# First head of an attention placed by engines, its scores waiting for fewer bits

### Which function is being tuned?

```python
B, H, S, D = 2, 8, 768, 64          # 16 heads; proj is 64 x 6
q_bits = einsum(q, proj) > 0; k_bits = einsum(k, proj) > 0
mask = (bucket of q_bits) == (bucket of k_bits)        # 6 bits, 64 buckets
scores = where(mask, q @ k.T / 8, -1e9)
attn = softmax(scores) @ v                             # per head
x = attn as 1536 x 512
h = x @ w_in;  x = (s * relu(h)**2 + b) @ w_out        # 512 -> 2048 -> 512
h = x @ w_in2; x = (h * relu6(h + 3) / 6) @ w_out2
```

### What does the change do?

In head 0 nothing is moved by DMA any more: ScalarE writes two more pieces (the high part of k across partitions, then the low part of q), and GpSimd one (the low part of k). GpSimd's scaling of q into `y_qk` comes behind the low parts. The first matmul of scores waits for two pieces of bits, the second half of the keys for the third, and the fourth tile for the fourth. The second head's rows are loaded as soon as the first head's are there, and its moves come ahead of the loads of the heads after it. The counts for the waits of later heads are adapted.

```diff
--- before.py
+++ after.py
@@ -142,7 +142,8 @@
         consts_done, cols_done, proj_step = sem("consts_done"), sem("cols_done"), sem("proj_step")
         proj_blank, signs_done, rows_done, table_loaded = sem("proj_blank"), sem("signs_done"), sem("rows_done"), sem("table_loaded")
         scaled, hi_done, lo_done = sem("scaled"), sem("hi_done"), sem("lo_done")
-        first_hi, first_lo, first_parts, first_bits = sem("first_hi"), sem("first_lo"), sem("first_parts"), sem("first_bits")
+        first_hi, first_lo, first_bits = sem("first_hi"), sem("first_lo"), sem("first_bits")
+        first_parts, pool_parts = sem("first_parts"), sem("pool_parts")
         z_ready, bits_done = sem("z_ready"), sem("bits_done")
         parts_placed, bits_placed = sems(2, "parts_placed"), sems(2, "bits_placed")
         scores_ready, max_done, exp_done = sem("scores_ready"), sem("max_done"), sem("exp_done")
@@ -180,9 +181,8 @@
             return slice(k * TOK + batch * SEQ, k * TOK + (batch + 1) * SEQ)
 
 
-
         def all_placed(h):
-            return (h // 2 + 1) * 96 - (0 if h % 2 else 48)
+            return (h // 2 + h % 2) * 96
 
         def all_bits_placed(h):
             return (h // 2 + h % 2) * 64
@@ -212,7 +212,8 @@
         def _(sp):
             def load_raw(h):
                 if h == 2:
-                    sp.wait_ge(first_parts, 3)
+                    sp.wait_ge(first_parts, 4)
+                    sp.wait_ge(pool_parts, 1)
                     sp.wait_ge(first_lo, 2)
                 if h >= 3:
                     sp.wait_ge(lo_done, h - 2)
@@ -238,17 +239,6 @@
                 sp.dma_start(words(y[bottom, 0]), words(low[top])).then_inc(placed, 16)
                 sp.dma_start(words(y[top, 1]), words(low[bottom])).then_inc(placed, 16)
 
-            def place_first():
-                x, y, placed = x_qk[0], y_qk[0], parts_placed[0]
-                top, bottom = slice(0, HD), slice(HD, P)
-                sp.wait_ge(first_hi, 1)
-                sp.wait_ge(hi_done, 1)
-                sp.dma_start(words(x[top, 1]), words(hi[0][bottom])).then_inc(placed, 16)
-                load_raw(1)
-                sp.wait_ge(first_lo, 2)
-                sp.dma_start(words(y[bottom, 0]), words(lo[0][top])).then_inc(placed, 16)
-                sp.dma_start(words(y[top, 1]), words(lo[0][bottom])).then_inc(placed, 16)
-
             def place_bits(h):
                 x, placed, rows = x_qk[h % 2], bits_placed[h % 2], slice(HD, XR)
                 sp.wait_ge(bits_done, h)
@@ -307,18 +297,21 @@
                     sp.dma_start(out[blk, m], result[:, m]).then_inc(stored, 16)
 
             load_raw(0)
-            place_first()
+            sp.wait_ge(raw_loaded[0], 16)
+            load_raw(1)
             load_v(0)
             sp.dma_start(s_col[:], s.partition_broadcast(P)).then_inc(sb_loaded, 16)
             sp.dma_start(b_col[:], b.partition_broadcast(P)).then_inc(sb_loaded, 16)
             load_raw(2)
             for h in range(NH):
+                if h == 0:
+                    place(1)
                 if h + 3 < NH:
                     load_raw(h + 3)
                 if h + 1 < NH:
                     load_v(h + 1)
-                    place(h + 1)
-                if h + 1 < NH:
+                    if h:
+                        place(h + 1)
                     place_bits(h + 1)
                 if h >= 2:
                     bring_together(h - 2)
@@ -356,18 +349,22 @@
 
             def split_high(h):
                 pool.wait_ge(scaled, h)
-                if h >= 2:
+                if h == 2:
+                    pool.wait_ge(first_parts, 4)
+                    pool.wait_ge(first_lo, 2)
+                    pool.wait_ge(z_ready, 2)
+                if h >= 3:
                     pool.wait_ge(parts_placed[h % 2], all_placed(h - 2))
                     pool.wait_ge(z_ready, h)
-                    if h == 2:
-                        pool.wait_ge(first_lo, 2)
-                    else:
-                        pool.wait_ge(lo_done, h - 2)
+                    pool.wait_ge(lo_done, h - 2)
                 g.tensor_copy(hi[h % 2][:], raw[h % 2][:]).then_inc(hi_done, 1)
 
             def split_low(h):
                 pool.wait_ge(hi_done, h + 1)
-                if h >= 2:
+                if h == 2:
+                    pool.wait_ge(first_parts, 4)
+                    pool.wait_ge(z_ready, 2)
+                if h >= 3:
                     pool.wait_ge(parts_placed[h % 2], all_placed(h - 2))
                     pool.wait_ge(z_ready, h)
                 g.tensor_tensor(lo[h % 2][:], raw[h % 2][:], words(hi[h % 2][:]), ALU.subtract).then_inc(lo_done, 1)
@@ -455,10 +452,15 @@
             later = slice(HALF, SEQ)
             pool.wait_ge(raw_loaded[0], 16)
             g.tensor_scalar(hi[0][:, later], raw[0][:, later], q_scale[:], 1.0, ALU.mult, ALU.mult).then_inc(hi_done, 1)
-            g.tensor_scalar(y_qk[0][0:HD, 0], raw[0][0:HD], q_scale[0:HD], 1.0, ALU.mult, ALU.mult
-                            ).then_inc(first_parts, 1)
             g.memset(words(pt_hi[:, :, P:BW]), 1.0).then_inc(ones_done, 1)
             g.memset(words(pt_lo[:, :, P:BW]), 0.0).then_inc(ones_done, 1)
+            pool.wait_ge(first_lo, 2)
+            g.tensor_scalar(y_qk[0][0:HD, 0], raw[0][0:HD], q_scale[0:HD], 1.0, ALU.mult, ALU.mult
+                            ).then_inc(pool_parts, 1)
+
+            pool.wait_ge(pool_parts, 1)
+            g.tensor_scalar(y_qk[0][0:HD, 1], words(lo[0][HD:P]), 1.0, 1.0, ALU.mult, ALU.mult).then_inc(pool_parts, 1)
+            pool.wait_ge(pool_parts, 2)
             scale_queries(1)
             split_high(1)
             split_low(1)
@@ -613,6 +615,9 @@
             sc.activation(hi[0][:, 0:HALF], raw[0][:, 0:HALF], ACT.Copy, scale=q_scale[:]).then_inc(first_hi, 1)
             sc.activation(x_qk[0][0:HD, 0], raw[0][0:HD], ACT.Copy, scale=q_scale[0:HD]).then_inc(first_parts, 1)
             sc.activation(y_qk[0][HD:P, 1], raw[0][HD:P], ACT.Copy).then_inc(first_parts, 1)
+            sc.activation(x_qk[0][0:HD, 1], raw[0][HD:P], ACT.Copy).then_inc(first_parts, 1)
+            act.wait_ge(first_lo, 2)
+            sc.activation(y_qk[0][HD:P, 0], words(lo[0][0:HD]), ACT.Copy).then_inc(first_parts, 1)
             for i in range(NU + LAG):
                 h, t = divmod(i, QT)
                 if t == 2 and h:
@@ -810,18 +815,22 @@
 
             def scores(u):
                 h, t = divmod(u, QT)
-                if t == 0:
+                if t == 0 and h:
                     pe.wait_ge(parts_placed[h % 2], all_placed(h))
-                    if h:
-                        pe.wait_ge(bits_placed[h % 2], all_bits_placed(h))
-                    else:
-                        pe.wait_ge(first_parts, 3)
-                        pe.wait_ge(first_bits, 4)
+                    pe.wait_ge(bits_placed[h % 2], all_bits_placed(h))
+                if u == 0:
+                    pe.wait_ge(first_parts, 4)
+                    pe.wait_ge(pool_parts, 2)
+                    pe.wait_ge(first_bits, 2)
+                if u == QT // 2:
+                    pe.wait_ge(first_bits, 4)
                 if u >= 2:
                     pe.wait_ge(exp_done, u - 1)
                 x, y, queries = x_qk[h % 2], y_qk[h % 2], slice(t * P, (t + 1) * P)
                 for c in range(2):
                     keys = slice(c * HALF, (c + 1) * HALF)
+                    if (u, c) == (0, 1):
+                        pe.wait_ge(first_bits, 3)
                     mm(scores_at(u)[:, c], x[:, 0, queries], x[:, 1, keys], start=True, stop=False)
                     m = mm(scores_at(u)[:, c], y[:, 0, queries], y[:, 1, keys], start=False, stop=True)
                 m.then_inc(scores_ready, 1)
```

### Where does the old version spend its time?

The page is one execution under the profiler, slowest core; times in us unless marked ns, Lnnn a source line. Parts: engine busy times, 40 slices in busy tenths (PEclk is TensorE's granted clock), DMA queues, the critical chain, the costliest instruction groups (busy, mean ns, idle before and its releaser), DMA issues.

```text
span 761.5 us, 10764 instructions
## 1 busy us (share of the span) xinstructions
PE 748.1 (98%) x3744; PEld 647.5 (85%) x3744; DVE 354.9 (47%) x508; ACT 425.6 (56%) x784; POOL 416.7 (55%) x385
## 2 busy tenths in 40 slices
PE   5999999999999999999999999999999999999998
PEld 4999999999988888888888888888888888888886
DVE  5888888888884443342324232332222222232222
ACT  3778888888785444454445444454444444444443
POOL 6338679668755686645454545454545454545452
PEclk9999999999999999999999999999999999999999
DMA  6476877877842543232323333323234323342321
GB/s 188 130 194 163 209 179 176 207 177 191 208 106 73 146 116 111 88 107 85 109 92 95 99 102 87 107 90 105 93 102 139 111 87 108 91 158 92 102 70 55
DMA packets 51061, 94.20 MB, mean 124 GB/s; under 512 B 11440, under 2 KB 14464, under 8 KB 51008
## 3 DMA queue, kind: packets, MB, share of 16 engines
q1 hardware_dynamic: 50848, 93.52, 43.8%
q10 hardware_dynamic: 160, 0.01, 0.0%
HBM read 66.07 MB, written 3.24 MB: 91 GB/s over the span
## 4 chain that ended last, share of the span: by engine, by line
PE 97%; DVE 1%; ACT 0%; DMA 0%; issue 0%; ACTq 0%; DVEq 0%
PE ring L873 34%; PE out_acc L856 9%; PE trans L837 9%; PE ring L895 9%; PE trans L895 9%; PE ring L897 8%; PE trans L897 8%; PE ring L825 4%; PE ring L826 4%; PE out_acc L807 2%; DVE neg_max L668 0%; DVE x_qk L720 0%; DMA proj_raw<-in_proj 0%; PE out_acc L792 0%; DVE pt_lo L678 0%
## 5 line engine op out<-in xcount | busy, mean ns | idle before, releaser
L443 POOL TENSOR_TENSOR wo_lo<-w_raw,wo_hi 128x512 fp32r<-128x512 f32 x96 | 126.1, 1313 | 254.4 <-ACT wo_hi L571 254.3
L873 PE MATMUL ring<-x_hi,wi_hi 128*128 128x512 f32 x384 | 149.5, 389 | 0.0
L873 PE MATMUL ring<-x_lo,wi_hi 128*128 128x512 f32 x384 | 149.4, 389 | 0.0
L873 PE MATMUL ring<-x_hi,wi_lo 128*128 128x512 f32 x384 | 149.4, 389 | 0.0
L578 ACT ACTIVATE act_raw<-ring 128x512 f32<-128x512 f32 x96 | 57.4, 598 | 134.7 <-PE ring L873 134.7
L438 POOL TENSOR_TENSOR wi_lo<-w_raw,wi_hi 128x512 fp32r<-128x512 f32 x96 | 124.3, 1295 | 3.5 <-ACT wi_hi L565 3.5
L745 DVE SCALAR_TENSOR_TENSOR act_raw<-act_raw,ring 128x512 f32<-128x512 f32 x48 | 33.0, 688 | 156.3 <-ACT act_raw L578 156.3
L742 DVE SCALAR_TENSOR_TENSOR act_raw<-act_raw,s_col 128x512 f32<-128x512 f32 x48 | 44.7, 930 | 131.3 <-ACT act_raw L578 131.3
L668 DVE TENSOR_REDUCE neg_max<-ring 128x1 f32<-128x768 f32 x96 | 91.5, 953 | 24.3 <-PE ring L826 22.0
L535 ACT ACTIVATE probs<-ring,neg_max 128x768 f32<-128x768 f32 x96 | 87.2, 909 | 26.3 <-DVE neg_max L668 26.3
L678 DVE TENSOR_TENSOR pt_lo<-trans,pt_hi 128x512 fp32r<-128x512 f32 x144 | 94.6, 685 | 13.0 <-ACT pt_hi L543 11.8
(11 more groups left out here) (115 smaller groups left out, 1319.5 us busy)
## 6 DMA issues: line engine op xcount, KB each, us to landing
w_raw<-in_w_in SPq DMA_DIRECT2D x96, 256.0 KB, 2.7
w_raw<-in_w_out SPq DMA_DIRECT2D x96, 256.0 KB, 2.5
raw<-in_qk SPq DMA_DIRECT2D x16, 384.0 KB, 3.5
inv_rows<-inv_dram SPq DMA_DIRECT2D x16, 384.0 KB, 4.4
y_qk<-lo SPq DMA_DIRECT2D x16, 192.0 KB, 4.6
v_raw<-in_v SPq DMA_DIRECT2D x16, 192.0 KB, 3.4
x_qk<-act_hi SPq DMA_DIRECT2D x16, 192.0 KB, 4.1
y_qk<-act_hi SPq DMA_DIRECT2D x16, 192.0 KB, 4.6
```

Of the source, the lines that this page charges most:

```text
L443: g.tensor_tensor(wo_lo[u % 2][:], w_raw[:, (2 * u + 1) % RW], words(wo_hi[u % 2][:]), ALU.subtract).then_inc(wo_lo_done, 1)
L873: m = mm(hid[u % 2], a[u % 2][:, w], c[:, x], start=n == 0, stop=n == 3 * KT - 1)
```

### How long did it take before?

| | before |
|---|---|
| time, median of 3 runs | 764.12 us (763.86 to 765.07) |
| the profiled execution's own time | 763.27 us |
| its span | 761.5 us |
| TensorE matmul busy | 748.1 us (98%) |
| TensorE weight load | 647.5 us (85%) |
| VectorE / ScalarE / GpSimd busy | 354.9 / 425.6 / 416.7 us |
| TensorE idle until its first matmul | 6.3 us |
| TensorE idle until the first scores, after the hash | 1.9 us |

### What happened to the run time?

The edit hardly moved the run time (-0.32%).

The kernel after takes 761.38 us (median of 7 runs, 760.75 to 762.10), the kernel before in the same comparison 763.86 us (763.61 to 765.07). The ratio is 0.9968 with a 95% interval of 0.9957 to 0.9979, so the gain is 2.5 us, between 1.6 and 3.3. The profiled execution of after took 762.10 us, the longest of its seven, with a span of 760.4 us. The spans of the two profiles, 761.5 and 760.4 us, show only 1.1 us of it.

A forecast was written before the change was run, and what follows sets the result against it. The prediction took TensorE, busy all the time from 25 us on, to bound the kernel. 764.12 - 2.2 (sooner first scores) - 0.4 (sooner clock rise) = 761.5 us, range 760.0 to 762.8 us.

The forecast's parts named there:

- the two main terms: Before head 0's first scores: fewer bits awaited (1.36 us) and a shorter VectorE cast (0.7 to 0.9), together 2.1 to 2.3 us.
- a third, small term: With the gap before the first scores nearly closed, TensorE's clock may rise sooner relative to the work: 0.4 us.
- the pair of bit operations of 1.36 us: At head 0's first scores: the first matmul needs two pieces, so the pair starting at 8.97 us leaves the path.
- 0.7 to 0.9 us: Moving GpSimd's scaling behind the low parts shortens VectorE's 1.03 us cast, pulling low parts, hash and bits forward this much.
- a side condition: Before head 0's scores: pieces replacing the DMA moves are ready by 7.6 (ScalarE) and 7.8 us (GpSimd), before 8.3.
- What is left at head 1's scores reaches the end: From 25 us on TensorE is always busy and the waits run on it, so all the early shift reaches the end.
- The way to a slower kernel that the prediction named: Slow copies or stalled VectorE make head 1's bits late, starving TensorE at the head change: about 766 us; slower 0.03.

The follow-up runs named there:

- fewer bits alone: Kernel before with only the waits for bits relaxed, head 0's moves still by DMA and GpSimd's scaling still early: 763.70 us, ratio 0.9996.
- the warmed kernel: Kernel after with 15 transposes of the identity, results unread, put on TensorE ahead of the first hash: 760.91 us, ratio to before 0.9954.

### Why was the prediction right?

The forecast was 761.5 us with a range of 760.0 to 762.8, and the kernel took 761.38 us. The direction, the place and the two main terms hold; a third, small term does not, and that the sum came within 0.1 us is partly luck.

**Main cause.** The first scores of head 0 start 2.12 us sooner, counted from the moment at which VectorE begins its product of the proj weights (6.48 us before, 4.36 after), and from head 1's first scores to the end the kernel takes 736.4 to 736.5 us in every one of eight traces (before, after and six variants), so that nothing eats the shift behind that point. The 2.12 us have two parts that add up:

- 1.27 us because the first scores no longer wait for all four pieces of hash bits. With that wait alone put back, the kernel took 763.12 us (ratio to before 0.9987, where the whole change has 0.9968), and the scores came 1.27 us later. The prediction read it from the pair of bit operations of 1.36 us.
- 0.85 us because GpSimd's scaling of 64x768 no longer runs against VectorE's cast of 128x44. The cast took 1.03 us beside it and 0.19 us without it. With the scaling alone put back at its old place the cast took 1.03 us again, the scores came 0.83 us later, and the kernel took 762.35 us (ratio 0.9978). The prediction gave this 0.7 to 0.9 us. The Trainium skill ("GPSIMD Engine Reference", on the SBUF interfaces) says that GpSimd shares these with VectorE, with contention for VectorE's instructions in a two-port mode or with two SBUF inputs; the cast's 1.03 against 0.19 us agrees in its direction, and no run here shows which port or mode it was.

**What the prediction took for a side condition was a part of the cause.** It held that what replaces the DMA moves "must fit", and it fitted: ScalarE's pieces ended at 7.80, GpSimd's at 7.99, the bits that release the scores at 8.40. But it did not say that the moves had been a gate themselves. With the relaxed waits for bits alone, and the moves still by DMA, the kernel took 763.70 us, ratio 0.9996 (0.9987 to 1.0005): no gain. The scores then waited the same 1.89 us, now for the DMA of the low parts, though their bits were ready 1.43 us earlier. The trace of before names only the bits as releaser. They ended at 10.33 us; the last move was issued at 7.25 us, and the two moves of low parts took 2.8 to 3.1 us to land, so that it landed between 10.0 and 10.4 us. So the 1.27 us belong to the engines' copies and the relaxed waits together, and neither of the two has them alone.

**What is left at head 1's scores reaches the end.** The prediction argued this from TensorE being busy 15.00 of 15.00 us from 25 us on, and the marks of the eight traces bear it out. Between the first scores and that mark a single execution can lose or win a microsecond, as the next paragraph shows, but the medians carry about the whole shift: 1.27 us at the scores went with 1.45 us of time when the wait for all bits was put back, and 0.83 us with 0.8 us when the early scaling was. The sooner issue of the second head's loads and moves has no share in it: with the old order of issues, and head 1's moves issued at 12.75 in place of 9.90 us, the kernel took 761.65 us (ratio 0.9969), and TensorE waited for none of them.

**The term that failed** is the 0.4 us for a sooner rise of TensorE's clock relative to the work. No trace shows one. From the first transposes to head 1's scores it took 10.82 us in the trace of before and 11.79 in that of after, 0.97 us longer: the clock rose at about 18.4 us in both, though the work stood 1.93 us earlier in the second. In two variants of the kernel before (TensorE kept busy first; fewer bits alone) this stretch took 11.04 and 11.74 us, in four of the kernel after 11.44 to 11.84. So it is not a constant of the kernel, the profiled execution of before has the shortest of eight, and the two profiles show 1.1 us where the medians show 2.5. Whether the kernel after draws a long stretch more often can't be told from one trace of each; if it does, that costs, and does not bring, a part of a microsecond. The Trainium skill ("TensorE: Matmul & The Clock Gate", Part 1, "What's actually happening") says of the warm-up that the same kernel shows different numbers of slow matmuls from one run to the next. The runs agree in kind: of six executions of the kernel after with TensorE kept busy ahead of the hash, three had a mean granted clock of 0.996 and took 761.6 to 761.8 us, and two had 1.000 and took 758.8 and 759.0.

**Where luck comes in.** The two terms that hold, 2.2 us off the 764.12 us that the prediction started from, give 761.9 us; the 0.4 us for the clock brought it to 761.5. No run bears that term out, and it happened to fill the place of two other things: the kernel before took 763.86 us in the comparison, 0.26 less than 764.12, and 0.36 us of the gain have no explanation.

**What stays open.** The medians differ by 2.48 us and the shift explains 2.12; the rest lies within the interval (1.6 to 3.3 us). It may be chance, the clock (in the kernel before with TensorE kept busy first, executions with a mean granted clock of 0.996 and of 0.993 were 0.6 to 1.4 us apart), or executions of the kernel before in which the moves land later than in its trace (one variant of it waited until 11.32 us for them); nothing was run that tells these apart.

The way to a slower kernel that the prediction named, slow copies across partitions, a stalled VectorE and bits of head 1 that come late, did not happen. A copy across partitions of 64x768 took 0.84 us on ScalarE and 0.83 on GpSimd, no more than one that stays; VectorE's first pair of bits took 1.37 us in both kernels, in the kernel after with GpSimd at work on its pieces beside it; and TensorE waits for nothing at head 1's scores.

### What carries over to other kernels?

A wait is put down to the producer that came last; before its removal is priced, look up when the others came, since one that comes at almost the same time keeps the whole wait alive, and two such gates pay only when both are opened. In a ramp ahead of a stretch where one engine is never idle, every microsecond counts in full, and a short operation that takes five times what its size suggests is worth a look at what GpSimd does at that moment. Where the clock's rise scatters by a microsecond between executions, count a shift from a mark ahead of it and behind it, and not by the spans of two profiles.

### What did the runs show of the hardware?

- VectorE's cast of 128x44 from SBUF took 1.03 us with a GpSimd operation of 0.90 us started 0.10 or 0.11 us ahead of it, and 0.19 us without (four traces with, four without). It ended about 0.2 us behind GpSimd's operation, as if it had stood still for all of it.
- The cast is not the only one. VectorE's product of proj, with two inputs of 128x44 from SBUF, starts 0.27 to 0.31 us behind a GpSimd scaling of 128x384 in all eight traces, takes 0.33 to 0.36 us and ends 0.04 or 0.05 us behind the scaling each time, whenever it began; the next product of that size (its result is fp32r), with GpSimd idle, takes 0.20 us. No run moved that scaling, so that the cause is an inference, and the 0.15 us that might be had there are an estimate. Beside GpSimd's memsets of 0.17 us the cast took 0.19 us. VectorE's first pair of bits, read from PSUM, took 1.37 us both with GpSimd at work beside nearly all of it (after) and with GpSimd idle for its first half (before).
- TensorE kept busy from 2.13 us on ran its first scores at 2.4 GHz, lost that level in a wait of 1.39 us and ran the next 6 us at 1.2 GHz (granted clock 0.50). What busy work ahead of a ramp with gaps in it brings depends on the execution: three of six, with a mean granted clock of 0.996, took 761.6 to 761.8 us, as long as the kernel after without it (761.38), and two, with 1.000, took 758.8 and 759.0.
- In the traces where no earlier rise is recorded, the profile gives a granted clock of 1.00 for stretches in which 384 columns show 0.52 us; the same duration stands at 0.50 in the warmed kernel. At the start of an execution the durations of the matmuls tell the level, and the column of the granted clock does not.
